# The first head pair of a fused attention and mixture kernel: warm-up operand, split of the mask work, order of early transfers and steps

**Profiler page.** How to read it: one execution, slowest core, us unless ns; L and a number is a source line. 1 busy time by engine, 2 the same in 40 slices (tenths; PEclk the granted TensorE clock), 3 DMA queues, 4 the chain that set the end, 5 groups by cost and what they waited for, 6 DMA issues and landing times.

```text
span 810.5 us, 13370 instructions
## 1 busy us (share of the span) xinstructions
PE 776.7 (96%) x4279; PEld 688.0 (85%) x4279; DVE 562.9 (69%) x966; ACT 492.6 (61%) x975; POOL 456.2 (56%) x404
## 2 busy tenths in 40 slices
PE   6899999999998999999999999995999999999997
PEld 4799899899996889999999999894788888888886
DVE  4788888888896787887778887975354444544451
ACT  4678878878898898778778877954123224222100
POOL 3335265265157687557647654516895659954810
PEclk9999999999999999999999999995999999999999
DMA  8997987975840850960692040074752727561100
GB/s 193 191 218 168 209 168 168 210 167 130 200 154 21 288 186 0 314 220 1 211 356 86 1 186 23 0 223 169 242 192 74 247 68 248 179 234 28 64 36 19
DMA packets 71842, 123.42 MB, mean 152 GB/s; under 512 B 33342, under 2 KB 36126, under 8 KB 67680
## 3 DMA queue, kind: packets, MB, share of 16 engines
q1 hardware_dynamic: 64176, 90.71, 41.9%
q10 hardware_dynamic: 5056, 25.56, 9.4%
q0 software_dynamic: 2544, 6.31, 2.1%
HBM read 60.26 MB, written 34.24 MB: 117 GB/s over the span
## 4 chain that ended last, share of the span: by engine, by line
PE 88%; ACT 5%; issue 3%; DVE 3%; POOL 1%; DMA 1%; POOLq 0%; SPq 0%; ACTq 0%; DVEq 0%
PE ps L1405 7%; PE ps L1493 5%; PE ps L1495 5%; PE ps L1494 5%; PE ps L1527 5%; PE ps L1528 5%; PE ps L1526 5%; PE ps L1671 4%; PE ps L1673 4%; PE ps L1672 4%; PE ps L1697 4%; PE ps L1696 4%; PE ps L1695 4%; PE ps L1417 4%; PE ps L1393 4%; PE ps L1394 4%
## 5 line engine op out<-in xcount | busy, mean ns | idle before, releaser
L789 POOL TENSOR_TENSOR split<-wraw,split 128x512 f32 (+1 forms) x112 | 140.3, 1293 | 53.4 <-ACT split L950 49.9
L950 ACT ACTIVATE split<-wraw 128x512 f32 (+1 forms) x128 | 68.8, 619 | 140.5 <-PE ps L1697 52.0
L1119 DVE TENSOR_TENSOR ptl<-ps,pth 128x512 fp32r<-128x512 f32 x144 | 98.8, 686 | 35.9 <-ACT pth L884 34.1
L764 POOL TENSOR_TENSOR hw<-hw,ha 128x384 f32<-128x384 f32 x64 | 65.4, 1022 | 72.4 <-ACT hw L962 72.4
L884 ACT ACTIVATE pth<-ps 128x512 fp32r<-128x512 f32 x144 | 86.6, 602 | 30.9 <-PE ps L1405 30.7
L1099 DVE TENSOR_REDUCE negmax<-ps 128x1 f32<-128x768 f32 x96 | 91.1, 949 | 6.5 <-PE ps L1394 6.5
L875 ACT ACTIVATE pr<-ps,negmax 128x768 f32<-128x768 f32 x96 | 86.8, 904 | 5.7 <-DVE negmax L1099 5.7
L1405 PE MATMUL ps<-cst,pr 128*128 128x128 f32 x576 | 88.2, 274 | 1.8 <-ACT pr L875 1.8
L1493 PE MATMUL ps<-xh,wih 128*128 128x384 f32 x256 | 86.2, 337 | 1.0 <-DVE hp L1155 1.0
L1495 PE MATMUL ps<-xh,wil 128*128 128x384 f32 x256 | 86.3, 337 | 0.0
L1494 PE MATMUL ps<-xl,wih 128*128 128x384 f32 x256 | 85.9, 336 | 0.0
(11 more groups left out here) (213 smaller groups left out, 2012.7 us busy)
## 6 DMA issues: line engine op xcount, KB each, us to landing
routed<-blank SPq DMA_DIRECT2D x33, 771.0 KB, 14.4
wraw<-in_moe_w ACTq DMA_DIRECT2D x24, 1024.0 KB, 5.5
wraw<-in_moe_w SPq DMA_DIRECT2D x8, 1024.0 KB, 5.7
operand<-qk_hi SPq DMA_DIRECT2D x31, 192.0 KB, 4.5
operand<-qk_hi SPq DMA_DIRECT2D x15, 384.0 KB, 4.9
operand<-qk_lo SPq DMA_DIRECT2D x30, 192.0 KB, 4.3
operand<-mask SPq DMA_DIRECT2D x14, 384.0 KB, 5.3
xg<-routed SPq DMA_DIRECT2D x19, 256.0 KB
```

What stands on the lines that cost most here:

```text
L789: pool.tensor_tensor(split_piece(E_LO[x], ring, k), wraw[:, x, i, :], split_piece(E_HI[x], ring, k).bitcast(F32), ALU.subtract).then_inc(e ...
L1119: dve.tensor_tensor(ptl[:, at:at + CW], ps[:, 4 + c % 2, :], pth[:, at:at + CW].bitcast(F32), ALU.subtract).then_inc(ptl_done, 1)
```

**Starting point.**

| | before |
|---|---|
| time, median of 3 runs | 814.49 us (814.44 to 814.61) |
| the profiled execution: time, span | 812.37 us, 810.5 us |
| TensorE busy | 776.7 us, 96% of the span |
| VectorE, ScalarE, GpSimd busy | 562.9, 492.6, 456.2 us |
| mean granted TensorE clock | 0.987 |
| chain that ended last | TensorE 88%, ScalarE 5%, issue 3%, VectorE 3% |

**Reference program.**

```python
q_bits = (einsum('bhsd,dk->bhsk', q, proj) > 0)      # 2 x 8 heads, 768 rows, 64 wide; 6 bits
k_bits = (einsum('bhsd,dk->bhsk', k, proj) > 0)
mask   = q_bucket[:, :, :, None] == k_bucket[:, :, None, :]
scores = where(mask, q @ k.T / 8, -1e9)
attn   = softmax(scores)                             # rows, + 1e-9 in the denominator
x      = attn @ v
# then: x @ w_in -> P(h) / (Q(|h|) + 1e-6) -> @ w_out
# then: argmax gate over 8 experts, relu(x @ w1[e]) @ w2[e], scaled
```

**Modification.**

- The warm-up matmuls read a scratch tile (`ptl`), cleared first, instead of the projection tile; ScalarE's copies of the projection wait for the clearing of that tile and not for the warm-up.
- Three of the eight first masks go from VectorE to ScalarE (`Relu` with a scale of 2^100 and a bias of -5 times that), a copy of one operand row goes from ScalarE to GpSimd, and both low projections stand ahead of the first selector matmul.
- SyncE issues the rows of the first operand between the four loads of the second pair; the selector constants have a semaphore of their own.
- The second pair's preparation steps stand in slots 3 and 6 to 14, where they stood in 1 to 4, 8 to 10 and 12 to 14.
- Three filler matmuls of 128x512 each stand before slot 0 and in slots 3, 4 and 6.
- The transfers of the first head's output are issued between the two heads' operand rows of the third pair, instead of after its mask rows.

```diff
+    c[:, C_CUT] = -BIG * (NBITS - 1)
         PREP_AT = [1, 2, 3, 4, 8, 9, 10, 12, 13, 14]
+        PREP_AT_1 = [3, 6, 7, 8, 9, 10, 11, 12, 13, 14]
-            return PAIR_SLOTS * (p - 1) - (PREP_AHEAD if p > 1 else 0) + PREP_AT[k]
+            return PAIR_SLOTS * (p - 1) - PREP_AHEAD + PREP_AT[k] if p > 1 else PREP_AT_1[k]
...
-            sp.dma_start(csel[:, :], consts[:, C_SEL:C_SEL + 2 * P]).then_inc(s_const, 16)
+            sp.dma_start(csel[:, :], consts[:, C_SEL:C_SEL + 2 * P]).then_inc(s_csel, 16)
             sp.dma_start(cst[:, P:C_END], consts[:, P:C_END]).then_inc(s_const, 16)
-            load_qk(1)
-            first_rows()
+            load_qk_head(1, 0, 0)
+            load_qk_head(1, 0, 1)
+            sp.wait_ge(first_lo, 1)
+            sp.dma_start(operands[0][0][D:P, 0, 0:HALF]..., qk_lo[0][0:D, 0, 0:HALF]...).then_inc(s_op[0][0], 16)
+            load_qk_head(1, 1, 0)
+            sp.wait_ge(first_hi, 4)
+            sp.dma_start(operands[0][0][D:P, 2, :]..., qk_hi[0][0:D, 1, :]...).then_inc(s_op[0][0], 16)
+            sp.wait_ge(first_lo, 3)
+            sp.dma_start(operands[0][0][D:P, 0, HALF:S]..., qk_lo[0][0:D, 0, HALF:S]...).then_inc(s_late_lo, 16)
+            load_qk_head(1, 1, 1)
...
-                    for o in range(2):
-                        operand_rows(p + 1, o)
+                    operand_rows(p + 1, 0)
+                    if p == 1:
+                        o_rows(0)
+                    operand_rows(p + 1, 1)
...
                 if p >= 1:
-                    o_rows(2 * p - 2)
+                    if p >= 2:
+                        o_rows(2 * p - 2)
...
+            pool.wait_ge(first_lo, 4)
+            pool.tensor_copy(operands[0][0][0:D, 3, :], qk_lo[0][0:D, 1, :].bitcast(F32)).then_inc(first_own, 1)
...
-            act.wait_ge(warmed, 1)
+            act.wait_ge(zeroed, 2)
...
-            first_bits(0)
-            first_bits(1)
-            act.wait_ge(first_lo, 4)
-            act.activation(operands[0][0][0:D, 3, :], qk_lo[0][0:D, 1, :].bitcast(F32), ACT.Copy).then_inc(first_own, 1)
+            for half in range(2):
+                act.wait_ge(first_pe, 5 + half)
+                act.activation(bits[:, half, :], ps[:, 4 + half, 0:HALF], ACT.Sign, bias=...).then_inc(first_act, 1)
+            def first_word(half, o):
+                act.wait_ge(first_pe, 7 + 2 * half)
+                act.activation(operands[0][o][other, 1, c], ps[other, FIRST_SEL[2 * half], 0:HALF], ACT.Relu,
+                               scale=BIG, bias=cst[other, C_CUT:C_CUT + 1]).then_inc(first_high, 1)
+            first_word(1, 0)
+            first_word(0, 1)
+            first_word(1, 1)
...
+            dve.memset(ptl[:, 0:CW].bitcast(F32), 0.0).then_inc(zeroed, 1)
             dve.memset(wproj[:, :, :].bitcast(F32), 0.0).then_inc(zeroed, 1)
...
             first_mask(0, 0, 0)
-            first_mask(0, 0, 1)
             first_mask(0, 1, 0)
-            first_mask(1, 0, 0)
             first_mask(1, 1, 0)
             first_mask(0, 1, 1)
+            first_mask(1, 1, 1)
...
-                if s in (0, 2):
-                    first_mask(1, s // 2, 1)
...
+            def keep_warm(n, bank):
+                for i in range(n):
+                    pe.matmul(ps[:, bank, :], ptl[:, 0:P], ptl[:, 0:CW], start=True, stop=True)
             pe.wait_ge(zeroed, 1)
-            for i in range(9):
-                mm = pe.matmul(ps[:, 7, :], wproj[:, 0, :], wproj[:, :, :].rearrange("p x n -> p (x n)"), start=True, stop=True)
-            mm.then_inc(warmed, 1)
+            keep_warm(9, 7)
...
             first_proj_hi(1)
+            first_proj_lo(1)
             pe.wait_ge(sel_made, 1)
             first_sel(0)
-            first_proj_lo(1)
             first_sel(1)
+            keep_warm(3, 3)
...
                 if prep_at(s):
                     step(*prep_at(s))
+                if s == 3:
+                    pe.wait_ge(first_dve, 4)
+                if s in (3, 4, 6):
+                    keep_warm(3, 6)
```

More of the change, by code:

```diff
@@ L54 @@
 C_TINY = 3 * P
-C_RANK = C_TINY + 1
+C_CUT = C_TINY + 1
+C_RANK = C_CUT + 1
 C_BASE = C_RANK + E
@@ L298, in build @@
         s_late_lo = sem("s_late_lo")
-        warmed = sem("warmed")
+        first_high = sem("first_high")
+        s_csel = sem("s_csel")
         prep_pe = sem("prep_pe")
@@ L523, in _, with load_qk_head @@
             sp.dma_start(cst[:, 0:P], consts[:, 0:P]).then_inc(s_ident, 16)
+            def load_qk_head(p, o, x):
+                sp.dma_start(nat[p % 2][:, x, :, o, :], (q_h, k_h)[x][2 * p + o, :, :, :]).then_inc(s_qk[p % 2], 16)
             def load_qk(p):
@@ L531, in load_qk @@
                 for o in range(2):
-                    for x, src in ((0, q_h), (1, k_h)):
-                        sp.dma_start(nat[p % 2][:, x, :, o, :], src[2 * p + o, :, :, :]).then_inc(s_qk[p % 2], 16)
+                    load_qk_head(p, o, 0)
+                    load_qk_head(p, o, 1)
             def load_v(p):
@@ L559, in mask_rows @@
                 sp.dma_start(operands[p % 2][o][other, 1:4:2, :].bitcast(F32), mask[other, 0:2, :].bitcast(F32)).then_inc(s_op[p % 2][o], 16)
[L561 to L569, removed]
             def inverse_out(p):
@@ L593, in _ @@
                     sp.dma_start(nat[0][:, 0, ts, o, :], q_h[o, :, ts, :]).then_inc(landed, 16)
-            sp.dma_start(csel[:, :], consts[:, C_SEL:C_SEL + 2 * P]).then_inc(s_const, 16)
+            sp.dma_start(csel[:, :], consts[:, C_SEL:C_SEL + 2 * P]).then_inc(s_csel, 16)
             sp.dma_start(cst[:, P:C_END], consts[:, P:C_END]).then_inc(s_const, 16)
-            load_qk(1)
-            first_rows()
+            load_qk_head(1, 0, 0)
+            load_qk_head(1, 0, 1)
+            sp.wait_ge(first_lo, 1)
+            sp.dma_start(operands[0][0][D:P, 0, 0:HALF].bitcast(F32), qk_lo[0][0:D, 0, 0:HALF].bitcast(F32)).then_inc(s_op[0][0], 16)
+            load_qk_head(1, 1, 0)
+            sp.wait_ge(first_hi, 4)
+            sp.dma_start(operands[0][0][D:P, 2, :].bitcast(F32), qk_hi[0][0:D, 1, :].bitcast(F32)).then_inc(s_op[0][0], 16)
+            sp.wait_ge(first_lo, 3)
+            sp.dma_start(operands[0][0][D:P, 0, HALF:S].bitcast(F32), qk_lo[0][0:D, 0, HALF:S].bitcast(F32)).then_inc(s_late_lo, 16)
+            load_qk_head(1, 1, 1)
             load_v(0)
@@ L837, in _ @@
             first_split(1)
-            act.wait_ge(s_const, 32)
+            act.wait_ge(s_csel, 16)
             act.activation(sel[:, :], csel[:, :], ACT.Copy).then_inc(sel_made, 1)
-            def first_bits(half):
-                act.wait_ge(first_pe, 5 + 3 * half)
+            act.wait_ge(s_const, 16)
+            for half in range(2):
+                act.wait_ge(first_pe, 5 + half)
                 act.activation(bits[:, half, :], ps[:, 4 + half, 0:HALF], ACT.Sign, bias=cst[:, C_TINY:C_TINY + 1]).then_inc(first_act, 1)
-            first_bits(0)
-            first_bits(1)
-            act.wait_ge(first_lo, 4)
-            act.activation(operands[0][0][0:D, 3, :], qk_lo[0][0:D, 1, :].bitcast(F32), ACT.Copy).then_inc(first_own, 1)
+            def first_word(half, o):
+                c, other = slice(half * HALF, (half + 1) * HALF), slice((1 - o) * D, (2 - o) * D)
+                act.wait_ge(first_pe, 7 + 2 * half)
[4 more added lines that the diff above has]
+            first_word(1, 1)
             def step(p, k):
@@ L1059, in first_mask @@
                 bank, row = ps[other, FIRST_SEL[2 * half + x], 0:HALF], operands[0][o][other, 2 * x + 1, c]
-                dve.wait_ge(first_pe, 6 + 3 * half + x)
+                dve.wait_ge(first_pe, 7 + 2 * half + x)
                 if x == 0:
@@ L1119, in lo @@
                 dve.tensor_tensor(ptl[:, at:at + CW], ps[:, 4 + c % 2, :], pth[:, at:at + CW].bitcast(F32), ALU.subtract).then_inc(ptl_done, 1)
-            dve.wait_ge(zeroed, 2)
+            dve.wait_ge(zeroed, 3)
             for s in range(NSLOT):
@@ L1350, in step @@
                 wait(pe, prep_out, m)
+                if m == 0:
+                    pe.wait_ge(first_dve, 1)
+                    pe.wait_ge(first_high, 2)
                 if k < 4:
@@ L1383, in scores @@
                     pe.wait_ge(first_own, 3)
-                    pe.wait_ge(first_dve, 5)
+                    pe.wait_ge(first_dve, 3)
+                    pe.wait_ge(first_high, 1)
                 if g == HT:
@@ L1387, in scores @@
                 if g == NT:
-                    pe.wait_ge(first_dve, 8)
+                    pe.wait_ge(first_dve, 5)
+                    pe.wait_ge(first_high, 3)
                 wait(pe, exp_done, g - 1)
```

**Forecast.** The attention was taken as bound by TensorE working in order, so only its idle time could be won. Terms 2.0 + 2.2 - 1.1 = 3.1 us gave 811.4 us, range 809.9 to 813.4.

**Effect.** About level: a run takes 0.2% less time than it did.

Measured beside the kernel before, 20 executions of each, the changed kernel takes 812.27 us by the median (810.9 to 813.65) against 813.79 us (811.96 to 817.23): ratio 0.998, 95% interval 0.9971 to 0.9989, or 1.5 us less. A later comparison of the same two kernels gave 0.9968 (0.9956 to 0.9981).

A forecast was written before the change was run, and what follows sets the result against it.

The forecast's parts named there:

- The earlier first scores: Opening of the attention: first scores move from 14.40 to about 12.4 us, 2.0 us won by earlier splits and fewer VectorE masks.
- The fifth score tile: Second pair's preparation steps no longer delay scores after the first exponential; tile moves from 22.59 to about 18.2, claimed 2.2 us.
- head start: The earlier start of the first scores in the attention's opening, put at 2.0 us.
- 1.1 us given back: Three preparation steps move to slots 6 to 8, so nine follow in nine slots and cost TensorE waits: 1.1 us lost.
- The moved output transfers: Transfers of the first head's output, issued earlier: said not to have been late, so counted as nothing.
- nearly all of the change lies in the first 35 us: Attention's opening: only time in which TensorE does nothing useful can be won, nearly all of it there.
- The way to a slower kernel: Nine crowded steps wait 0.6 us each, twelve fillers of about 0.22 us fall on needed time: 8 us back, ending at 815.0.
- 7.5 us of idle time removed: The idle time the change removes, set against 8 us given back in the case of a slower kernel.
- the two cases that had chances of 0.75 and 0.20: Whole kernel: faster by over 0.2% had chance 0.75, within 0.2% had 0.20.

**Why the prediction was right in its direction and wrong in its parts.**

The main cause of the measured gain, 1.5 us by the first comparison and 2.4 by the second, is that the first scores start 0.8 to 1.1 us earlier, at 13.61 and 13.34 instead of 14.40 us, and that the first output's transfers go out early enough for the lead to be kept. At the first mixture matmul 0.3 and 0.7 us of it are left in the two traces, which are of executions longer than the mean at their clock; executions of equal mean clock differ by 0.86 us (811.78 against 812.64 us at a clock of 0.987, 813.02 against 813.91 at 0.985), though the same mean can stand for different stretches at half clock. With the first output's transfers alone put back the kernel took 813.82 us against 813.85 before: the gain was gone. Which of the edits ahead of the first scores (the warm-up operand, the split of the masks, the order of the transfers) brings how much of the earlier start was not run edit by edit; the traces show the table load and the splits 1.0 us earlier.

Over all executions the medians are 812.25 and 814.0 us, 1.75 us apart, which leaves about 0.9 us for the second cause, the clock. The clock falls less often: 48 of 78 executions of the kernel before have a mean granted clock below 0.985, none of 27 of the changed kernel. In a traced one of the former the clock was at half speed, that is 1.2 instead of 2.4 GHz, from 20.2 to 23.6 us, after a stretch with TensorE busy for half of the time, and that cost 0.61 us. The size of this second part isn't settled. Filler matmuls alone, added to the kernel before, left 1 of 12 executions below 0.985 and won 0.4 us by the medians, with an interval that includes none; with the fillers left out the changed kernel still took 812.36 us. And a lower mean clock isn't always a longer time: the 17 executions of the kernel before at 0.982 took 813.86 us by the mean, no more than its 15 at 0.985.

**The earlier first scores, predicted 2.0 us: right in mechanism, mis-sized.** The table load, which stood behind the warm-up matmuls, was to let the splits start 1.3 us sooner, and three first masks of VectorE instead of five were to bring 0.7 us more. It measured 0.79 us in one trace and 1.06 in another. The table load did leave the path, but the splits started at 7.01, 1.0 us and not 1.3 earlier, since the projection's transfer landed only at about 6.1, and ScalarE's four copies of it come before the splits. And the masks were no longer what ended last, as the prediction assumed, but the transfer of the key rows: issued at 9.60 behind a load, it took 4.0 us. With it issued ahead of that load it took 2.7 us and the scores started at 12.48, near the 12.4 that was predicted, with the first mixture matmul 1.24 and 0.79 us earlier than in the two traces of the changed kernel. The Trainium skill says, on the page DMA: Bandwidth & Descriptors, in the paragraph on HWDGE ordering under Queues, rings and completion order, that on each DMA engine descriptors are consumed in ring order; the 4.0 us behind the load against 2.7 ahead of it agree.

**The fifth score tile 2.2 us beyond the head start, less 1.1 us given back: wrong.** (From 22.59 to the 18.2 us that were forecast it is 4.4 us, so 2.4 beyond a head start of 2.0, not 2.2.) Without the preparation steps between them the third tile did start right behind the first exponential, 2.65 us earlier than before. But by the sixth tile nothing of that was left, the whole lead was 0.38 us: the first to the sixth tile took 11.75 us where it took 11.34. The step that failed is that only a part would be given back. The preparation of the second pair is a chain, each step waiting until the one before has been read from the same bank; its fourth eviction ended at 24.14 where it ended at 21.79, and TensorE, working in order, stood 0.70 us at the step behind it. The new slots moved waits; by themselves, in the kernel before, they made it slower, 814.84 against 813.86 us, partly by a wait of ScalarE of 1.0 us for the output transfers. With the old slots put back the changed kernel was slower too, by 0.66 us at a mean clock of 0.987, so the worth of the new ones hangs on the rest. Of the 0.4 us, the fillers are 0.3: without them it took 11.45 us from the first to the sixth tile.

**"The moved output transfers were not late, and I count nothing for them": wrong, and the costliest of the steps.** They weren't late before, but the margin may have been small: the last was issued at 58.84, and as no transfer of its kind took more than 5.7 us to land in that trace, it landed by 64.5 at the latest, for a write of ScalarE at 65.10. The new slots make SyncE's whole list later: the first operand rows of the second pair were issued at 26.98 instead of 24.62, at 28.53 with the new slots alone, and at 24.18 with the old slots in the changed kernel. With the output transfers in their old place the last was issued at 61.70, ScalarE waited 2.7 us for it, the clock fell behind the wait, and 3.7 us went in that execution, the slowest of ten; at equal mean clock the executions are 1.2 to 2.0 us longer (811.88 against 810.72 us at 0.989, 813.73 against 811.78 at 0.987). So not nearly all of the change lies in the first 35 us, as the prediction had it. I had asked whether the transfers were late in the kernel before and not whether they would be under the new order.

**No term for the clock: missing.** The prediction took the fillers for a cost alone, because the only trace had a granted clock of 1.00 over the whole attention. They cost 0.3 us, and without them 4 of 12 executions had a mean clock below 0.985, where none of 27 has with them. Two executions of the kernel before start their tiles at the same times up to 19.38 us, and the clock falls in one of them. The Trainium skill, on the page TensorE: Matmul & The Clock Gate under Part 1, says that the throttled state is the default and activity releases it, and that the moment of the release varies from run to run; the traces agree on the moment, as the clock came back at 571.0 us in one execution of the changed kernel and at 571.9 in another.

**The way to a slower kernel, 815.0 us by crowded steps and fillers on needed time, did not come.** It set 8 us given back against 7.5 us of idle time removed, and for the 7.5 it had no row. The fillers took 0.3 and not 2.6 us, and the longest wait of a crowded step up to the sixth tile was 0.70 us. The real danger was the one that the kernel with the output transfers put back showed.

The predicted 811.4 us lies 0.9 below the measured 812.27, which is inside its range of 809.9 to 813.4. That is partly luck: it was counted from 814.49 us, three executions of the kernel before, whose median over 20 is 813.79. The gain of 3.1 us was twice the 1.5 measured first, and 0.7 more than the 2.4 measured later. The ratio of 0.998 stands on the border of 0.2% between the two cases that had chances of 0.75 and 0.20. What stays open is how much of the gain is the clock's. Executions of the kernel before at a mean clock of 0.979 take 815.3 us on average, more than one stretch of half clock would explain, and no trace was of such an execution, nor of one at 0.982.

**What to carry to other kernels.**

When a change delays a chain that an engine's transfer list waits for, go through the whole list and compare each transfer's landing with its next use under the new order: the half microsecond of slack that is certain for the last of these transfers in the kernel before was not enough for a list that moved by more than two. A trace is one execution; where TensorE waits, look at the mean clocks and the times of many executions before calling filler matmuls a pure cost or a gain. And a row transfer that releases the first work should be issued ahead of bulk loads: the reordering of two lines won another 0.8 to 1.2 us by the attention's traces, though its median, 811.56 against 811.88 us, can't tell it from the changed kernel yet.

**What the runs showed of the hardware.**

- The granted clock fell in the opening after short waits: with TensorE busy for 1.48 of 3.00 us ahead of it in one run, and after waits of 1.21 and 0.65 us in another. It doesn't always: in the first trace of the kernel before, TensorE was busy for 1.47 of the same 3.00 us and the clock stayed. The stretch at half clock before the experts was 20.5 us long in three traces and 23.9 us in seven.
- A stretch of 3.4 us at half clock cost 0.61 us and not half of its length: TensorE was busy for all of the 3.00 us from 20 to 23 in it, and for 2.27 of them in the trace without a fall, so idle time took up part of the slower work.
- The same 192 KB of rows took 4.0 and 3.9 us to land behind one load of 192 KB, and 2.7 us ahead of it.
